# The sums of the softmax out of the values' product on 64 rows, inverted and spread by VectorE

## What was changed

The ones beside v become 64 columns, so that the sums come out on rows 64 to 127 of O_ps, each row the same. VectorE transposes these rows in squares of 32 by 32 into inv_b, adds 1e-9 to one column of each square, inverts, and transposes back from an input that repeats each number 32 times, which leaves the inverse of the sums on every row. The two heads of a pair stand on the two halves of the partitions, and one multiply normalises both. The next head's product in O_ps now waits for both readers.

```diff
-LAG = {..., "take": 2, "sum": 2, "inv": 3, "inv_out": 3,
-       "inv_in": 4, "norm0": 5, "norm1": 4, "norm_high": 4, "norm_low": 4, ...}
-LAG = {"full": LAG, "bare": dict(LAG, sum=3, norm0=6, norm1=5, norm_high=5, norm_low=5)}
+LAG = {..., "take": 2, "sums": 2, "inv": 2, "spread": 2,
+       "norm": 2, "norm_high": 3, "norm_low": 3, ...}
+LAG = {"full": LAG, "bare": dict(LAG, inv=3, spread=3, norm=3)}
 DVE_PERIOD = {
-    "bare": ["s1", "s0", "norm1", "s4", "inv", "norm0", "x1", "x2", "x3", "x4", "W1", "norm_low", "W2"],
-    "full": ["s0", "inv", "norm1", "norm0", "x1", "s1", "norm_low", "G1", "x2", "s4", "x3", "G3", "W1", "G2",
+    "bare": ["s1", "s0", "inv", "spread", "s4", "norm", "x1", "x2", "x3", "x4", "W1", "norm_low", "W2", "sums"],
+    "full": ["s0", "x1", "s1", "norm_low", "x2", "sums", "G1", "inv", "s4", "x3", "spread", "G3", "norm", "W1", "G2",
              "x4", "W2"],
 }
 ACT_PERIOD = {
-    "bare": ["W1", "x1", "x2", "x3", "m", "x4", "W2", "norm_high", "take"],
+    "bare": ["W1", "x1", "x2", "x3", "norm_high", "m", "x4", "W2", "take"],
 SP_PERIOD = {
-    "bare": ["load", "copy_k", "W1", "sum", "copy_q", "W2", "load_v", "inv_out", "m", "inv_soon", "inv_in"],
-    "full": ["inv_in", "load", "G1", "sum", "inv_out", "copy_q", "W1", "load_v", "W2", "copy_k", "G3", "m", "G2"],
+    "bare": ["load", "copy_k", "W1", "copy_q", "W2", "load_v", "m"],
+    "full": ["load", "G1", "copy_q", "W1", "load_v", "W2", "copy_k", "G3", "m", "G2"],
 }
...
-        v_s = sb("v_s", [P, 2, NT, 2 * D + 1], F32R)
-        v_raw = sb("v_raw", [P, 2, NT, D + 1])
+        v_s = sb("v_s", [P, 2, NT, 3 * D], F32R)
+        v_raw = sb("v_raw", [P, 2, NT, 2 * D])
-        o_f = sb("o_f", [P, 4, S])
-        inv_b = sb("inv_b", [P, 2 * S])
+        o_f = sb("o_f", [P, 2, S])
+        inv_b = sb("inv_b", [P, S])
+        inv_squares = inv_b[:].rearrange("p (b i) -> p b i", i=SQUARE)
...
-                sp.dma_start(sums[0:D, pair % 2, :], o_f[D:D + 1, n % 4 - 1:n % 4 + 1, :])...
-                sp.dma_start(inv_d[pair, :].rearrange("(p c) -> p c", p=D), inv_sum[0:D, pair % 2, :])...
-                sp.dma_start(inv_b[0:D, :], inv_d[pair:pair + 1, :].partition_broadcast(D))...
...
                         pe.wait_ge(o_taken, n)
+                        pe.wait_ge(sums_turned, n)
...
-                        last = mm(O_ps[0:D + 1, o:o + m], v_of(n)[:, j, :], whole[n % 2][...], start=first, stop=end)
+                        last = mm(O_ps[:, o:o + m], v_of(n)[:, j, :], whole[n % 2][...], start=first, stop=end)
-                    mm(O_ps[0:D + 1, o:o + m], v_t[:, 0:D + 1], high, start=first, stop=False)
-                    mm(O_ps[0:D, o:o + m], v_t[:, D + 1:], high, start=False, stop=False)
-                    last = mm(O_ps[0:D + 1, o:o + m], v_t[:, 0:D + 1], low, start=False, stop=end)
+                    mm(O_ps[:, o:o + m], v_t[:, 0:2 * D], high, start=first, stop=False)
+                    mm(O_ps[0:D, o:o + m], v_t[:, 2 * D:], high, start=False, stop=False)
+                    last = mm(O_ps[:, o:o + m], v_t[:, 0:2 * D], low, start=False, stop=end)
...
+            def turn_sums(n):
+                half = D * (n % 2)
+                dve.wait_ge(valued["D"], n + 1)
+                V.transpose(inv_b[half:half + D, :], O_ps[D:P, O_AT:O_AT + S]).then_inc(sums_turned, 1)
+
             def inverse(n):
-                dve.wait_ge(sum_loaded[pair % 2], 16 * (pair // 2 + 1))
-                V.tensor_scalar(sum_eps[0:D, :], sums[0:D, pair % 2, :], 1e-9, None, ALU.add).then_inc(summed, 1)
+                dve.wait_ge(sums_turned, n + 1)
+                V.tensor_scalar(sum_eps[:], inv_squares[:, :, 0], 1e-9, None, ALU.add).then_inc(summed, 1)
                 dve.wait_ge(summed, pair + 1)
-                V.reciprocal(inv_sum[0:D, pair % 2, :], sum_eps[0:D, :]).then_inc(inverted, 1)
+                V.reciprocal(inv_sum[:], sum_eps[:]).then_inc(inverted, 1)
+
+            def spread(n):
+                dve.wait_ge(inverted, pair + 1)
+                V.transpose(inv_squares, inv_sum[:].unsqueeze(2).broadcast_to([P, S // SQUARE, SQUARE])).then_inc(inv_spread, 1)
 
             def normalise(n):
-                half, pair = D * (n % 2), n // 2
-                dve.wait_ge(inv_loaded[pair % 2], 16 * (pair // 2 + 1))
-                if n >= 2:
+                dve.wait_ge(inv_spread, pair + 1)
+                dve.wait_ge(o_taken, n + 1)
+                if pair > 0:
                     dve.wait_ge(x_lowed, pair)
-                V.tensor_tensor(x_f[half:half + D, :], o_f[0:D, n % 4, :], inv_b[0:D, S * (n % 2):S * (n % 2 + 1)],
-                                ALU.mult).then_inc(x_normed, 1)
+                V.tensor_tensor(x_f[:], o_f[:, pair % 2, :], inv_b[:], ALU.mult).then_inc(x_normed, 1)
...
             def take(n):
+                half, pair = D * (n % 2), n // 2
                 act.wait_ge(valued["D"], n + 1)
-                if n >= 4:
-                    act.wait_ge(x_normed, n - 3)
-                    act.wait_ge(sum_loaded[n // 2 % 2], 16 * (n // 4))
-                A(o_f[0:D + 1, n % 4, :], O_ps[0:D + 1, O_AT:O_AT + S], ACT.Copy).then_inc(o_taken, 1)
+                if pair >= 2:
+                    act.wait_ge(x_normed, pair - 1)
+                A(o_f[half:half + D, pair % 2, :], O_ps[0:D, O_AT:O_AT + S], ACT.Copy).then_inc(o_taken, 1)
```

More of the change, by code:

```diff
@@ L40 @@
 MAX_ROW = 3 * P // 4
+SQUARE = 32
 SCORES = {"1": (1, 2), "0": (3, 0), "4": (4,)}
@@ L82 @@
 DVE_DONE = [g + 1 - ACT_DONE[g] for g in range(N_GROUPS)]
[L87 to L91, removed]
-LAG = {"full": LAG, "bare": dict(LAG, sum=3, norm0=6, norm1=5, norm_high=5, norm_low=5)}
+LAG = {"x1": 1, "x2": 1, "x3": 1, "x4": 1, "vA": 2, "vB": 2, "vC": 2, "vD": 2, "take": 2, "sums": 2, "inv": 2, "spread": 2,
+       "norm": 2, "norm_high": 3, "norm_low": 3, "split": -1, "load": -1, "load_v": 0, "split_v": 1}
+LAG = {"full": LAG, "bare": dict(LAG, inv=3, spread=3, norm=3)}
 PE_PERIOD = {
@@ L273, in program @@
         pt = [(pt_h, pt_l), (x_idle[:, 0:PT_COLS], x_idle[:, PT_COLS:2 * PT_COLS])]
-        o_f = sb("o_f", [P, 4, S])
-        m_t = o_f[3 * P // 4:3 * P // 4 + NT, :, 0:P]
-        inv_b = sb("inv_b", [P, 2 * S])
+        o_f = sb("o_f", [P, 2, S])
+        m_t = sb("m_t", [NT, 2, P])
+        inv_b = sb("inv_b", [P, S])
+        inv_squares = inv_b[:].rearrange("p (b i) -> p b i", i=SQUARE)
         after = place[0]
-        v_pairs = [sb("v_even", [P, 2, NT, D + 1], at=v_at), v_raw]
+        v_pairs = [sb("v_even", [P, 2, NT, 2 * D], at=v_at), v_raw]
         whole = [sb("whole0", [P, PT_COLS], at=pt_at), sb("whole1", [P, PT_COLS], at=x_at + 8 * KM * S)]
@@ L288, in program @@
         x_f = sb("x_f", [P, S])
-        sums = sb("sums", [P, 2, 2 * S // D])
-        sum_eps = sb("sum_eps", [P, 2 * S // D])
-        inv_sum = sb("inv_sum", [P, 2, 2 * S // D])
+        sum_eps = sb("sum_eps", [P, S // SQUARE])
+        inv_sum = sb("inv_sum", [P, S // SQUARE])
         assert place[0] <= nc.sbuf_usable_end
@@ L326, in program @@
         H_ps = [O_ps[:, 0:TC], O_ps[:, BANK:BANK + TC], M_ps[:, 0:TC], M_ps[:, BANK:BANK + TC]]
-        inv_d = nc.dram_tensor("inv_d", (N_MAIN // 2, 2 * S), F32, kind="Internal").ap()
         ident_in_sem, ident_set = sem("ident_loaded"), sem("ident_set")
@@ L333, in program @@
         m_loaded = [sem("m_loaded%d" % n) for n in range(2)]
-        sum_loaded = [sem("sum_loaded%d" % n) for n in range(2)]
         v_loaded = [sem("v_loaded%d" % n) for n in range(2)]
         w_loaded = [sem("w_loaded%d" % n) for n in range(N_WIDE + KF1 + LATER)]
-        inv_stored, inv_loaded = sem("inv_stored"), [sem("inv_loaded%d" % n) for n in range(2)]
         y_stored = [sem("y_stored%d" % m) for m in range(KM)]
@@ L351, in program @@
         pt_low = {s: sem("pt_low_" + s) for s in STEPS}
-        summed, inverted = sem("summed"), sem("inverted")
+        sums_turned, summed, inverted, inv_spread = sem("sums_turned"), sem("summed"), sem("inverted"), sem("inv_spread")
         valued = {s: sem("valued_" + s) for s in VALUES}
@@ L469, in load_wide @@
                              ).then_inc(w_loaded[3 * half + j], 16)
[L472 to L487, removed]
             def store_y(g):
@@ L505, in step @@
                     maxima(n)
[L506 to L511, removed]
                 elif name == "weights":
@@ L672, in values @@
                     if n < N_WHOLE:
-                        last = mm(O_ps[0:D + 1, o:o + m], v_of(n)[:, j, :], whole[n % 2][:, PT_AT[i]:PT_AT[i] + m], start=first, stop=end)
+                        last = mm(O_ps[:, o:o + m], v_of(n)[:, j, :], whole[n % 2][:, PT_AT[i]:PT_AT[i] + m], start=first, stop=end)
                         continue
-                    mm(O_ps[0:D + 1, o:o + m], v_t[:, 0:D + 1], high, start=first, stop=False)
-                    mm(O_ps[0:D, o:o + m], v_t[:, D + 1:], high, start=False, stop=False)
```

(42 more changed lines are left out.)

## The program it belongs to

```python
scores = q @ k.T / sqrt(D)                       # per batch and head
scores = where(pos_q // 64 >= pos_k // 64, scores, -1e9)
attn = exp(scores - max(scores))
attn = attn / (sum(attn) + 1e-9)
x = (attn @ v) laid out as (B*S, H*D)            # 2304 x 512
h = max(max(x @ w1, x @ w2), x @ w3)             # 512 -> 768
x = h @ w_out                                    # 768 -> 512
h = x @ w_in                                     # 512 -> 2048
out = (h * cos(h)) @ w_out2                      # 2048 -> 512
```

## The kernel as it stood

| | before |
|---|---|
| median of 3 runs | 915.23 us (914.63 to 916.16) |
| span of the profiled execution | 912.8 us |
| TensorE (PE) busy | 893.2 us, 98% |
| VectorE (DVE) busy | 502.2 us, 55% |
| ScalarE (ACT) busy | 501.9 us, 55% |
| GpSimd (POOL) busy | 204.4 us, 22% |
| DMA packets, bytes | 53078, 58.31 MB |

### One profiled run, no edit

One profiled execution on the slowest core, in us unless ns is written; L12 is line 12 of the kernel. 1 busy time (PEld: TensorE's weight loads), 2 busy tenths in 40 slices (PEclk: granted clock), 3 DMA queues, 4 the chain that ended last, 5 costly groups with the idle time before them and its releaser, 6 DMA issues.

```text
span 912.8 us, 15363 instructions
## 1 busy us (share of the span) xinstructions
PE 893.2 (98%) x5609; PEld 829.3 (91%) x5609; DVE 502.2 (55%) x1008; ACT 501.9 (55%) x997; POOL 204.4 (22%) x198
## 2 busy tenths in 40 slices
PE   8987999999999999999999999999999999999997
PEld 6765999999999999999999999999999998999996
DVE  4466884554544536331113588576576576576564
ACT  4555764454545445421232688566666566566664
POOL 8653452434333434210434000000000000000000
PEclk9989999999999999999999999999999999999999
DMA  5866522323223232101410600200200200200000
GB/s 133 203 163 148 160 56 78 79 73 86 53 80 77 68 93 54 53 26 59 154 61 9 238 1 1 70 1 1 69 0 0 69 0 0 69 0 0 35 1 36
DMA packets 53078, 58.31 MB, mean 64 GB/s; under 512 B 26146, under 2 KB 36619, under 8 KB 53019
## 3 DMA queue, kind: packets, MB, share of 16 engines
q1 hardware_dynamic: 52874, 57.45, 22.6%
q10 hardware_dynamic: 144, 0.07, 0.0%
HBM read 38.34 MB, written 9.51 MB: 52 GB/s over the span
## 4 chain that ended last, share of the span: by engine, by line
PE 86%; DVE 6%; ACT 4%; issue 2%; DMA 2%; SPq 1%; POOL 0%; POOLq 0%; ACTq 0%; DVEq 0%
PE M_ps L699 8%; PE M_ps L701 8%; PE M_ps L700 8%; PE S_ps L788 4%; PE S_ps L787 4%; PE S_ps L786 4%; PE O_ps L764 3%; PE O_ps L762 3%; PE O_ps L763 3%; PE M_ps L764 3%; PE M_ps L762 3%; PE M_ps L763 3%; PE M_ps L709 3%; PE M_ps L711 3%; PE M_ps L710 3%; PE S_ps L601 3%
## 5 line engine op out<-in xcount | busy, mean ns | idle before, releaser
L699 PE MATMUL M_ps<-x,w_h 128*128 128x288 f32 x576 | 171.3, 297 | 1.1 <-DVE x L847 1.1
L701 PE MATMUL M_ps<-x,w_h 128*128 128x288 f32 x576 | 169.6, 294 | 0.0
L700 PE MATMUL M_ps<-x,w_l 128*128 128x288 f32 x576 | 169.6, 294 | 0.0
L699 PEld LDWEIGHTS M_ps<-x,w_h 128*128 128x128 f32 x576 | 108.1, 188 | 3.1 <-DVE x L847 1.4
L819 DVE TENSOR_REDUCE neg_max<-S_ps 128x1 fp32r<-128x192 f32 (+4 forms) x160 | 71.1, 483 | 71.4 <-PE S_ps L601 71.2
L700 PEld LDWEIGHTS M_ps<-x,w_l 128*128 128x128 f32 x576 | 108.2, 188 | 0.1
L701 PEld LDWEIGHTS M_ps<-x,w_h 128*128 128x128 f32 x576 | 108.1, 188 | 0.0
L1113 ACT ACTIVATE away<-rest 128x384 f32<-128x384 f32 x96 | 50.5, 526 | 98.9 <-DVE rest L928 98.9
L1207 POOL TENSOR_TENSOR h_l<-h_f,h_h 128x288 fp32r<-128x288 f32 x48 | 39.7, 828 | 223.0 <-ACT h_h L1046 223.0
L858 DVE TENSOR_TENSOR m_tmp<-M_ps,m_tmp 128x288 f32<-128x288 f32 x48 | 22.0, 457 | 120.0 <-PE M_ps L701 119.8
L1028 ACT ACTIVATE pt_h<-T_ps 128x448 fp32r<-128x448 f32 (+1 forms) x88 | 44.2, 502 | 74.5 <-PE T_ps L649 74.0
(11 more groups left out here) (121 smaller groups left out, 2273.1 us busy)
## 6 DMA issues: line engine op xcount, KB each, us to landing
qk_hl<-qk_hm SPq DMA_DIRECT2D x64, 144.0 KB, 2.5
qk_raw<-qT SPq DMA_DIRECT2D x32, 144.0 KB, 3.1
qk_raw<-kT SPq DMA_DIRECT2D x32, 144.0 KB, 3.4
w_raw<-w SPq DMA_DIRECT2D x12, 384.0 KB, 4.8
inv_b<-inv_d SPq DMA_DIRECT2D x16, 288.0 KB, 3.8
y_d<-y_out SPq DMA_DIRECT2D x32, 144.0 KB, 1.8
y_raw<-y_d SPq DMA_DIRECT2D x6, 768.0 KB, 4.7
out<-o_out SPq DMA_DIRECT2D x18, 256.0 KB, 2.2
```

The source lines that it names most:

```text
L699: mm(o, w_h, x_h, start=k == 0, stop=False)
L700: mm(o, w_l, x_h, start=False, stop=False)
L701: last = mm(o, w_h, x_l, start=False, stop=k == KM - 1)
```

## Measured

The kernel now needs 0.68% more time.

| | before | after |
|---|---|---|
| median | 915.69 us (914.63 to 917.22, 4 runs) | 920.51 us (919.88 to 921.77, 4 runs) |
| ratio, 95% interval | | 1.0068 (1.0048 to 1.0088) |
| span of the profiled execution | 912.8 us | 918.6 us |
| PE busy; idle (span less busy) | 893.2; 19.6 us | 899.7; 18.9 us |
| DVE busy | 502.2 us | 526.4 us |

The change makes the kernel slower.

The account below looks back on a forecast made before the run. TensorE was taken to bound the kernel (893.2 of 912.8 us busy); -13 us of waits and clock, +4.4 us of weight loads and +3 us of VectorE delays gave about -5.5 us: likeliest 910 us, range 904 to 916.5.

Parts of the forecast that it names:

- -13 + 3: Forecast sum without the width's 4.4 us: about 13 us of waits and clock removed, 3 us of VectorE delays added.
- TensorE bounds the kernel: Whole kernel: TensorE busy 893.2 of 912.8 us; only its gaps, clock and matmul length can move the end.
- Wider weights expose their loads: Values' matmuls: weights of 128 columns instead of 65 load 52 ns longer; 0.2 us a head, 4.4 us over 22 heads.
- About 13 us of waits and lower clock can go: Sums and inverses skip three transfers, so TensorE's waits and the lower clock behind them go: about 13 us together.
- The waits named: TensorE's waits for o_f (2.22 and 1.76 us), x (1.15), h_l (1.75) and a late qk_hl copy (perhaps 1).
- ScalarE's copy (2.22 us): A values' matmul waited 2.22 us for copy o_f, held by late normalisation; clock 0.50 behind it costs some 3 us.
- x (1.15 us): A matmul group at 87.98 us waited 1.15 us for x; counted among the waits that can go.
- h_l (1.75 us): A group at 419.14 us waited 1.75 us behind the last pair's normalisation; lower clock behind it costs 1.7 us.
- the late transfer (1.1 us): A late qk_hl copy, queued behind SyncE's transfers, was forecast to take perhaps 1 us that can go.
- The second wait for ScalarE's copy: A second TensorE wait for o_f, 1.76 us, with about 0.5 us of clock behind it, was to go.
- VectorE's added work costs 3 us: First 90 us: inverse and spreading delay the last maxima four times, up to 0.8 us each; room in paired part.
- Strongest way to the other side: Case for slower: DMA and VectorE set the early stage, gaps only move, loads and maxima delays stay; about 919 us.

## Afterwards

### Why the prediction was wrong

The forecast was 910 us, and the kernel took 920.5 us against 915.7 us: slower (ratio 1.0068, 1.0048 to 1.0088), where faster was thought likeliest. **The main cause of the measured loss is the width of the values' weights.** The kernel before, with its weights read 128 columns wide instead of 65 and nothing else changed, took 921.58 us against 915.52 us (ratio 1.0067, 1.0048 to 1.0086); the whole change has 1.0068. All the rest of the change came to nothing, within those intervals, where the forecast had -10 us for it (-13 + 3).

- *TensorE bounds the kernel, and only its gaps, its clock and the length of its matmuls move the end.* Right. From head 14 to head 31 TensorE waits for nothing in either kernel and loses 0.21 us a head.
- *Wider weights expose their loads: 0.2 us a head, 4.4 us in all.* The mechanism and the size per head were right: behind matmuls with 128-column weights that stream 64 or 128 columns the next one starts after 0.11 us instead of 0.06 us. Measured alone, the width costs 6.1 us (4.4 to 7.9 by the interval), so the term was probably too small. It counted the 22 heads whose product is three matmuls of split precision and left out the first ten, whose product is one fp32 matmul. Their matmuls are longer by the same amount: fourteen took 3.27 us instead of 3.05 us (2.38 + 0.89 against 2.22 + 0.83). No run tried those heads by themselves. The Trainium skill has in "TensorE: Matmul & The Clock Gate", section "LDWEIGHTS (loading the stationary operand)", that a load takes about its columns divided by 1.2, in ns; as an estimate by this, 128 columns take 107 ns and 65 take 54 ns. The trace agrees: 111 to 112 ns and 56 to 60 ns between starts.
- *About 13 us of waits and lower clock can go.* This is the step that failed. In the two profiles some 4 us went, 0.9 us of waiting and 3.2 us of clock, and new short holds of 2.5 us in the first 90 us came against them. The waits named did go, but for one: ScalarE's copy (2.22 us), x (1.15 us), h_l (1.75 us) and the late transfer (1.1 us). TensorE's idle time (span less busy) still fell only from 19.6 to 18.9 us, because other waits, for VectorE, took their place: for pt_l, the low half of the probabilities (2.22 us), for h_f (0.85 us), and for the maxima (1.58 and 1.54 us, where two of 2.53 and 1.22 us went). The second wait for ScalarE's copy (1.76 us, at 81 us) was a matter of the transfers only in part: the copy stood behind ScalarE's first copy of the normalised pair (norm_high), which waits for VectorE's multiply. Ahead of that multiply VectorE had idled 1.56 us for the sums' transfer, but the addition (1.00 us) and the multiply (1.83 us) were long as well, and the multiply still takes 1.71 us in the changed kernel. The wait is still there, with 2.95 us, now for the transposed sums, which stand behind VectorE's splits of the weights. The forecast also put 0.5 us of lower clock behind this wait. The lower clock there stood ahead of it, from 76 to 79 us, behind a wait of 2.53 us for the maxima that the forecast didn't count. Three rows of the kernel before, of TensorE's timeline, the windows and VectorE's timeline:

```profile
75.33 0.48 PE L615 MATMUL S_ps<-ident_r,neg_max 128*1 128x128 f32 x5 [2.53 <-DVE neg_max L819]
76.00:79.00 3.00, 3.00 (x9) 1.60 (x8) 2.13 (x3) 1.43 (x3) 2.85 (x3) 0.50 0.63 130
76.83 1.00 DVE L826 TENSOR_SCALAR sum_eps<-sums 64x18 f32<-64x18 f32 x1 [1.56 <-DMA sums<-o_f]
```

What really went is clock. Windows of the kernel before show a loss of 6.8 us (four us at 0.54, four at 0.61, two at 0.91, three at 0.50 and four at 0.57), those of the changed one 3.4 us (four us at 0.57, four at 0.59). The timed runs point the same way: a mean granted clock of 0.990 to 0.996, most often 0.992, in those of the kernel before, and of 0.994 to 0.996 in those of the changed one. The rows of the changed kernel (busy time of the five engines, granted clock, DMA share, GB/s):

```profile
34.00:38.00 4.00, 3.82 (x14) 3.03 (x15) 1.54 (x3) 1.76 (x3) 1.70 (x2) 0.57 0.83 227
129.00:133.00 4.00, 4.00 (x23) 3.96 (x22) 4.00 (x10) 2.10 (x4) 0.00 (x0) 0.59 0.50 112
```

- *VectorE's added work costs 3 us, in the first 90 us, and has room later.* The place was right and the size too small, and the later room was not there. VectorE's busy time grew by 24.2 us, 1.5 us a pair, where near 1 us was forecast; a transpose takes 0.77 to 0.79 us, not 0.65. Without the addition of 1e-9 the changed kernel took 917.57 us instead of 920.51 us (ratio 1.0017 instead of 1.0068). That takes away an operation whose median is 0.17 us, but which stood for 1.29 us at 31.08 us until GpSimd's instruction ended, ahead of the maxima that TensorE awaits. With spreading and normalising moved behind VectorE's last subtraction the changed kernel took 918.41 us (ratio 1.0034). That edit removes one stall of 2.22 us at 128.5 us, between heads 13 and 14, with the clock behind it, in a part where the forecast saw room. There was none: in the same stretch of the kernel before VectorE was already busy for 8.91 of 9 us (the third busy time of the row below). With both edits the kernel took 915.4 us (ratio 1.0006). The Trainium skill says in "SBUF — State Buffer", section "Who interferes with whom", that VectorE and GpSimd share one pair of ports, that in a two-port mode of VectorE whoever comes second is blocked until the other ends, and that a VectorE operation with two inputs in SBUF contends with a GpSimd operation that reads SBUF. The traces agree: the addition, the multiply (0.73 or 1.71 us) and the weights' splits (0.68 or 1.92 us) stretch beside GpSimd; the transposes stay at 0.77 to 0.79 us beside it or not.

```profile
120.00:129.00 9.00, 9.00 (x71) 8.59 (x70) 8.91 (x13) 5.74 (x14) 6.90 (x5) 1.00 0.14 37
```

- *Strongest way to the other side: the gaps only move, and every weight load and the delays of the maxima stay; 919 us.* This is near to what happened, in time (1.5 us short) and in kind: the gaps moved to other places and the loads stayed. The stall at 128 us was not in it, nor that 3.2 us of clock would go.

The ledger over the aligned matmuls of the two profiles: intervals behind the values' matmuls +7.2 us, short holds of 0.25 us in most of the first ten heads, ahead of the fourth group of score matmuls, +2.5 us (the sums' transpose now stands ahead of VectorE's first maxima; this was read from the traces and tried by no run of its own, but with the width alone, and no transpose, these intervals are 0.12 us in six of the ten heads, where the kernel before has that in eight and the changed kernel has 0.38 us in seven), waits -0.9 us, clock -3.2 us; together +5.6 us, of the 5.8 us between the spans. The first figure is 1 us above what the width cost alone when timed, within that measurement's interval. That the wait for the transposed sums is a matter of the order on ScalarE and VectorE was also only read, not tried.

### What to carry to other kernels

On an engine that is busy 98% of the time, a wider set of weights is paid on each matmul that streams too few columns to hide the load of the next one: count them in every stage of the kernel, not only in the one with the most. A wait that ends last can be taken off the sum only after a look at what ends second there: here four waits went and others took their place. Before work is put on VectorE, look not at its share of busy time over the whole span (55% here) but at how busy it is in that stretch, at what TensorE awaits behind the new operations, and at what GpSimd does at that moment.

### What the runs showed that was not expected

- An addition over 18 columns on VectorE took from 0.167 to 1.373 us in the changed kernel; a reciprocal of the same shape took 0.27 us beside GpSimd and without it. Leaving the addition out gained 2.9 us by the medians and about 4.7 us by the ratios, though its busy time is only 5.1 us in all 16 pairs together (7.3 us in the kernel before). Two of the sixteen, of 1.29 and 1.37 us, stood ahead of maxima for which TensorE waited 1.58 and 1.54 us.
- The granted clock does not follow a single wait. After 1.58 us idle at 34 us the changed kernel ran at half clock for some 3.4 us; the same kernel with its VectorE order changed idled 1.63 us at 34.05 us and stayed at full clock, and with both edits it idled 3.17 us at 79 us and also stayed there. A wait of 3.21 us at 79 us in the kernel without the addition was followed by a clock of 0.57 over 8 us. So a difference of 1.7 to 3.4 us in one profile can be clock alone. Timed runs carry the same spread: of the ten with both edits five had a mean clock of 0.999 and took 914.1 to 914.7 us, two had 0.993 and took 919.1 and 919.8 us. Only the ratio over many runs, with its interval, is to be trusted to a few us.
